# Linear attention feeding a mixture of experts: k's decay product and the first weights' negations on GpSimd

### What is the reference?

```python
f = 1.0 / (1.0 + np.exp(-f_logit))          # B, H, S, D = 4, 8, 768, 48
for t in range(S):
    state = f[:, :, t, :, None] * state + np.einsum('bhd,bhe->bhde', k[:, :, t], v[:, :, t])
    y[:, :, t] = np.einsum('bhd,bhde->bhe', q[:, :, t], state)

x = y.transpose(0, 2, 1, 3).reshape(3072, 384)
logits = x @ w_gate                          # 8 experts, 384 tokens each, highest logit first
out[mask] = np.maximum(x[mask] @ w1[e], 0.0) @ w2[e]
h = out @ w_in                               # 384 -> 2048
return (h * np.cos(h)) @ w_out               # 2048 -> 384
```

### Which lines change?

GpSimd computes kt in VectorE's place, after the scan `b` of the same chunk. ScalarE calls tanh two chunks ahead at an earlier place in its list, and the decay ahead of the copy of `u`. ScalarE no longer negates the 24 pieces during attention; GpSimd negates those columns behind attention in three instructions, each ahead of the adding transfer that needs it. Weight pieces come one per chunk, where the first batch brought two per chunk, and the last three are issued at the end. v is held and read without its padding from 48 to 64 columns, y has three buffers in place of two, and TensorE multiplies five 128x128 identities ahead of the first and last chunk's `at` times v of a batch.

```diff
-    FILL = 0
+    FILL_EDGE = 5
-        vin = sb("vin", [P, SLOTS, H, DP], where=big)
+        vin = sb("vin", [P, SLOTS, H, D], where=big)
-        y = sb("y", [P, 2, DM], where=big)
+        y = sb("y", [P, SLOTS, DM], where=big)
 # SyncE
                     sp.wait_ge(qt_done, n - SLOTS + 1)
+                    sp.wait_ge(kt_done, n - SLOTS + 1)
                     load_qk(n, s, D)
...
-                    if first:
-                        load_piece(n - SLOTS, c - SLOTS)
-                    else:
-                        sp.wait_ge(w_first_hi, n - NC + 1)
-                    load_piece(n, c)
+                    load_piece(n - SLOTS, (c - SLOTS) % NC)
                 if last:
+                    for p in range(NT - SLOTS, NT):
+                        load_piece(p, p % NC)
 # GpSimd
+                s = n % NC % SLOTS
+                pool.wait_ge(qk_loaded[s], n // NC * (32 * NC // SLOTS) + 32 * (n % NC // SLOTS + 1))
+                if n > 0:
+                    pool.wait_ge(a_done, 2 * n)
+                nc.gpsimd.tensor_tensor(kt[:, n % 2, :, :], zqk[:, s, 2], after[:, :, 1:C + 1], ALU.mult).then_inc(kt_done, 1)
...
+            def negated(start, end, own):
+                pool.wait_ge(w_first_hi, end // HALF_PIECE)
+                nc.gpsimd.tensor_scalar(w_lo[:, start:end], w_hi[:, start:end].bitcast(F32), -1.0, None, ALU.mult).then_inc(w_first_neg, 1)
+                pool.wait_ge(w_first_neg, own)
             pool.wait_ge(b_done, NT)
-            pool.wait_ge(w_neg, COL_IN // HALF_PIECE)
+            negated(0, COL_W2, 1)
             add_1(0)
+            negated(COL_W2, COL_IN, 2)
             add_2(0)
-            pool.wait_ge(w_neg, OUT_FROM)
+            negated(COL_IN, COL_OUT, 3)
             nc.gpsimd.dma_start(w_lo[:, COL_IN:COL_OUT], wfirst_dram[:, COL_IN:COL_OUT], accum_op=ALU.add, max_dma_last_dim=6144).then_inc(w_in_lo, 16)
 # ScalarE
+                    if ahead and older:
+                        half_tanh(bi + (c + 2) // NC, (c + 2) % NC)
                     if splitting:
                         piece_loaded(bi, c)
                         round_piece(n - PIECE_LAG)
...
                     if older:
                         y_over(bi if c > 0 else bi - 1, (c - 1) % NC, n - 1)
+                        if ahead:
+                            decay(bi + (c + 2) // NC, (c + 2) % NC)
...
-                    if splitting:
-                        act.wait_ge(w_first_hi, n - PIECE_LAG + 1)
-                    if not last or c < NC - 2:
-                        tanh(bi + (c + 2) // NC, (c + 2) % NC)
-                    if splitting:
-                        negate_piece(n - PIECE_LAG)
 # VectorE
-                nc.vector.tensor_tensor(kt[:, c % 2, :, :], zqk[:, c % SLOTS, 2], after[:, :, 1:C + 1], ALU.mult).then_inc(kt_done, 1)
 # TensorE
-                if not final:
-                    for i in range(FILL):
+                if not final and c in (0, NC - 1):
+                    for i in range(FILL_EDGE):
                         nc.tensor.matmul(pt[:, 0:P], ident[:], ident[:], start=True, stop=True)
...
+                    pe.wait_ge(kt_done, n + 1)
                     pe.wait_ge(qt_done, n + 1)
```

More of the change, by code:

```diff
@@ L11, with build @@
 AX = mybir.AxisListType
-def build(nc, q_dram, k_dram, v_dram, f_dram, wg_dram, zqk_dram, vpad_dram, wfirst_dram, w12_dram, out_dram):
+def build(nc, q_dram, k_dram, v_dram, f_dram, wg_dram, zqk_dram, vrow_dram, wfirst_dram, w12_dram, out_dram):
     P = 128
@@ L312, in build @@
         v_loaded = [sem(f"v_loaded{i}") for i in range(SLOTS)]
-        y_stored = [sem(f"y_stored{i}") for i in range(2)]
+        y_stored = [sem(f"y_stored{i}") for i in range(SLOTS)]
         ready = sem("route_consts")
@@ L361, in build @@
         w_neg = sem("w_neg")
+        w_first_neg = sem("w_first_neg")
         w1_lo = sem("w1_lo")
@@ L435, in values @@
         def values(n):
-            return vpad_dram[bass.ds(n, 1)].rearrange("o t h d -> (o t) h d")
+            return vrow_dram[bass.ds(n, 1)].rearrange("o t h d -> (o t) h d")
         def piece(p):
@@ L466, in redo_act @@
             with act.If(ok < 1):
-                for s in range(2):
-                    act.wait_ge(y_stored[s], 8 * NT)
+                for s in range(SLOTS):
+                    act.wait_ge(y_stored[s], 16 * NT // SLOTS)
                 with act.Fori(1, GROUPS + 1) as g:
@@ L587, in body @@
                     if not first or c >= STORE_LAG:
-                        store_y(n - STORE_LAG, (c - STORE_LAG) % 2)
-                    if first:
-                        load_piece(n - SLOTS, c - SLOTS)
-                    else:
-                        sp.wait_ge(w_first_hi, n - NC + 1)
-                    load_piece(n, c)
+                        store_y(n - STORE_LAG, (c - STORE_LAG) % SLOTS)
+                    load_piece(n - SLOTS, (c - SLOTS) % NC)
                 if last:
+                    for p in range(NT - SLOTS, NT):
+                        load_piece(p, p % NC)
                     sp.wait_ge(y_done, NT - SLOTS)
@@ L597, in body @@
                     for n in range(NT - STORE_LAG, NT):
-                        store_y(n, n % 2)
+                        store_y(n, n % SLOTS)
             batches(sp, body)
@@ L768, in gather @@
                                                  in_offset=bass.IndirectOffsetOnAxis(ap=idx[:, col:col + 1], axis=0)).then_inc(gathered[t], 16)
-            for s in range(2):
-                pool.wait_ge(y_stored[s], 8 * NT)
+            for s in range(SLOTS):
+                pool.wait_ge(y_stored[s], 16 * NT // SLOTS)
             pool.wait_ge(idx_set, 1)
             gather(0)
-            pool.wait_ge(w_neg, FIRST_PIECES)
+            pool.wait_ge(w_neg, FIRST_PIECES - OUT_FROM)
             nc.gpsimd.dma_start(w_lo[:, COL_OUT:COLS], wfirst_dram[:, COL_OUT:COLS], accum_op=ALU.add, max_dma_last_dim=6144).then_inc(w_out_lo, 16)
@@ L779, in _ @@
                     gather(e + 1)
-                    pool.wait_ge(w_neg, FIRST_PIECES + EXPERT_PIECES * e + EXPERT_PIECES // 2)
+                    pool.wait_ge(w_neg, FIRST_PIECES - OUT_FROM + EXPERT_PIECES * e + EXPERT_PIECES // 2)
                     add_1(e + 1)
-                    pool.wait_ge(w_neg, FIRST_PIECES + EXPERT_PIECES * (e + 1))
+                    pool.wait_ge(w_neg, FIRST_PIECES - OUT_FROM + EXPERT_PIECES * (e + 1))
                     add_2(e + 1)
@@ L792, in _, with half_tanh @@
         def _(act):
-            def tanh(bi, c):
+            def half_tanh(bi, c):
                 z = zqk[:, c % SLOTS, 0]
@@ L796, in tanh, with decay @@
                 nc.scalar.activation(z, z, ACT.Tanh, scale=0.5).then_inc(tanh_done, 1)
+            def decay(bi, c):
+                z = zqk[:, c % SLOTS, 0]
                 n = bi * NC + c
@@ L812, in y_over @@
                 act.wait_ge(y_turned, n + 1)
-                if not isinstance(n, int) or n >= 2:
-                    act.wait_ge(y_stored[c % 2], bi * (8 * NC) + 16 * (c // 2))
-                nc.scalar.copy(y[:, c % 2, :].rearrange("p (j n) -> p j n", j=NP), yl[:, :, 0:2 * D]).then_inc(y_copied, 1)
+                if not isinstance(n, int) or n >= SLOTS:
+                    act.wait_ge(y_stored[c % SLOTS], bi * (16 * NC // SLOTS) + 16 * (c // SLOTS))
+                nc.scalar.copy(y[:, c % SLOTS, :].rearrange("p (j n) -> p j n", j=NP), yl[:, :, 0:2 * D]).then_inc(y_copied, 1)
                 nc.scalar.copy(l_parts[:, bass.ds(n, 1)].rearrange("p o j e -> p (o j) e"), yl[:, :, 2 * D:2 * D + E]).then_inc(l_kept, 1)
@@ L838, in _ @@
             for c in range(2):
-                tanh(0, c)
+                half_tanh(0, c)
+                decay(0, c)
             def body(bi, first, last):
@@ L847, in body @@
                     splitting = not first or c >= PIECE_LAG
+                    ahead = not last or c < NC - 2
+                    if ahead and older:
+                        half_tanh(bi + (c + 2) // NC, (c + 2) % NC)
                     if splitting:
@@ L860, in body @@
                         nc.scalar.copy(u[:], pu).then_inc(u_copied, 1)
-                    if splitting:
-                        act.wait_ge(w_first_hi, n - PIECE_LAG + 1)
-                    if not last or c < NC - 2:
-                        tanh(bi + (c + 2) // NC, (c + 2) % NC)
-                    if splitting:
-                        negate_piece(n - PIECE_LAG)
+                    if not older:
+                        half_tanh(0, 2)
+                        decay(0, 2)
                 if last:
@@ L871, in body @@
                         act.wait_ge(w_stream[c], 16 * B)
-                    split_pieces(range(NT - PIECE_LAG, NT))
+                    for p in range(NT - PIECE_LAG, NT):
+                        round_piece(p)
             batches(act, body)
@@ L1018, in _ @@
             nc.vector.tensor_copy(seed_pairs, seed_laid[:].bitcast(F32)).then_inc(scans_ready, 1)
```

(9 more changed lines are left out.)

### Where does the old version spend its time?

How to read it: one execution, slowest core, us unless ns; L and a number is a source line. 1 busy time by engine, 2 the same in 40 slices (tenths; PEclk the granted TensorE clock), 3 DMA queues, 4 the chain that set the end, 5 groups by cost and what they waited for, 6 DMA issues and landing times.

```text
span 844.4 us, 15540 instructions
## 1 busy us (share of the span) xinstructions
PE 785.8 (93%) x5614; PEld 759.7 (90%) x5614; DVE 482.7 (57%) x973; ACT 469.6 (56%) x889; POOL 117.3 (14%) x200
## 2 busy tenths in 40 slices
PE   4898988777799999999999999999999999999995
PEld 4777776676699999999999999999999999999995
DVE  7889987777326625551663366156426624561662
ACT  4667866555528724942783386259427724942542
POOL 7422213000300120002012000201110120001001
PEclk9889989899899999999999999999999999999998
DMA  9988974960561814342362416144331714250000
GB/s 213 267 242 252 252 206 121 293 133 2 115 183 59 150 56 150 60 91 82 123 126 66 160 15 135 56 149 81 77 128 68 149 56 149 47 102 29 1 1 29
DMA packets 27801, 98.67 MB, mean 117 GB/s; under 512 B 4400, under 2 KB 7472, under 8 KB 25840
## 3 DMA queue, kind: packets, MB, share of 16 engines
q0 software_dynamic: 8480, 40.90, 23.1%
q1 hardware_dynamic: 19280, 57.24, 22.5%
HBM read 88.68 MB, written 9.44 MB: 116 GB/s over the span
## 4 chain that ended last, share of the span: by engine, by line
PE 76%; DVE 5%; issue 1%; POOL 0%; DMA 0%; ACT 0%; DVEq 0%; POOLq 0%; ACTq 0%
PE ps L1485 24%; PE ps L1487 24%; PE ps L1486 24%; PE ps L1408 2%; PE ps L1480 1%; PE ps L1397 1%; DVE junk L1167 1%; DVE junk L1146 1%; DVE ohl L1241 0%; DMA xg<-x_rows,idx 0%; DVE nth L1108 0%; PE ps L1304 0%; DVE Vx L1118 0%; POOL xg L767 0%; DVE at L1068 0%
## 5 line engine op out<-in xcount | busy, mean ns | idle before, releaser
L1485 PE MATMUL ps<-m_hi,w_hi 128*128 128x384 f32 x384 | 130.7, 340 | 0.2 <-DVE m_lo L1266 0.2
L1487 PE MATMUL ps<-w_hi,h_lo 128*128 128x384 f32 x384 | 129.7, 338 | 0.0
L1486 PE MATMUL ps<-w_lo,h_hi 128*128 128x384 f32 x384 | 129.3, 337 | 0.0
L1486 PE MATMUL ps<-m_lo,w_hi 128*128 128x384 f32 x384 | 129.0, 336 | 0.0
L1487 PE MATMUL ps<-m_hi,w_lo 128*128 128x384 f32 x384 | 129.0, 336 | 0.0
L1485 PE MATMUL ps<-w_hi,h_hi 128*128 128x384 f32 x384 | 128.9, 336 | 0.0
L1253 DVE SCALAR_TENSOR_TENSOR h_lo<-ps,h_hi 128x384 fp32r<-128x384 f32 x64 | 35.7, 557 | 151.7 <-ACT h_hi L938 151.7
L938 ACT ACTIVATE h_hi<-ps 128x384 fp32r<-128x384 f32 x64 | 31.5, 492 | 145.2 <-PE ps L1487 145.2
L1273 DVE TENSOR_TENSOR h_lo<-turn,h_hi 128x384 fp32r<-128x384 f32 x128 | 70.9, 554 | 57.6 <-ACT h_hi L961 57.6
L971 ACT ACTIVATE turn<-ps,quarter 128x384 f32<-128x384 f32 x128 | 73.6, 575 | 46.2 <-PE ps L1487 46.0
L965 ACT ACTIVATE turn<-turn 128x384 f32<-128x384 f32 x128 | 67.5, 527 | 42.4 <-DVE turn L1283 42.4
(11 more groups left out here) (238 smaller groups left out, 1514.8 us busy)
## 6 DMA issues: line engine op xcount, KB each, us to landing
w_lo<-in_w_dram POOLq DMA_DIRECT2D x16, 1536.0 KB, 11.1
w_raw<-in_w_dram SPq DMA_DIRECT2D x14, 1536.0 KB, 6.9
zqk<-in_zqk_dram SPq DMA_DIRECT2D x42, 192.0 KB, 3.8
vin<-in_vpad_dram SPq DMA_DIRECT2D x24, 256.0 KB, 4.1
w_raw<-in_wfirst_dram SPq DMA_DIRECT2D x24, 256.0 KB, 4.7
w_lo<-in_wfirst_dram POOLq DMA_DIRECT2D x2, 3072.0 KB, 25.8
x_rows<-y SPq DMA_DIRECT2D x24, 192.0 KB, 3.9
zqk<-in_zqk_dram SPq DMA_DIRECT2D x42, 96.0 KB, 4.0
```

Source lines behind the costliest of these rows:

```text
L1485: nc.tensor.matmul(out, w[0], x[0], start=first, stop=False)
L1486: nc.tensor.matmul(out, w[0], x[1], start=False, stop=False)
L1487: return nc.tensor.matmul(out, w[1], x[0], start=False, stop=last)
```

### What were the times without the change?

| | |
|---|---|
| median of 3 runs | 843.38 us (840.68 to 848.75) |
| profiled execution | 846.13 us, span 844.4 us |
| TensorE busy | 785.8 us (93%) |
| VectorE busy | 482.7 us (57%) |
| ScalarE busy | 469.6 us (56%) |
| GpSimd busy | 117.3 us (14%) |
| chain that ended last | TensorE 76%, VectorE 5% |

### Did it help?

Change in run time: +3.0%.

The changed kernel takes 868.15 us (median of 4 runs, 867.43 to 870.63) against 843.61 us for the kernel before (4 runs): ratio 1.0302, 95% interval 1.0268 to 1.0336, so about 24.5 us slower. The forecast was 834.5 us, in a range of 826 to 843 us.

What follows compares the result with a forecast made beforehand. VectorE was taken to bound attention; 9.6 us from shorter chunks and 2 us from the first chunks, against 2.5 us allowed for disturbance in the search, gave about -9 us: 834.5 us, range 826 to 843 us.

Steps and rivals of the forecast that it cites:

- TensorE waiting for the scaled k (kt) from GpSimd: Attention: GpSimd's kt slows VectorE or exceeds 2.5 us, losing 0.2 us per chunk; 850 us with the negations.
- I allow 2.5 us: Search: allowance for GpSimd's negations disturbing VectorE's work, where GpSimd was idle before.
- no more than 38 us for 12288 columns: Behind attention: GpSimd's negations, estimated in proportion to its add over 192 columns, early enough for the experts.
- VectorE did bound attention: Attention, 55 to 75 us: VectorE busy 19.35 of 20 us, TensorE 17.90, so VectorE is the limit.
- the 0.4 us forecast: Attention: with kt off VectorE a chunk falls from 5.0 to 4.6 us; 24 x 0.4 = 9.6 us.
- 1.58 us allowed: Attention: at most 1.58 us for GpSimd's kt of 512 columns, in proportion to 0.591 us for 192.
- The scan's wait for f: Attention: calling tanh and decay earlier should take some of the 10.7 us the scan waited.
- 11.6 us: Attention's expected gain: 9.6 us from 24 chunks and 2 us from the first chunks.
- 2 us from the first chunks: First chunks of attention: 2 us gained where two weight pieces per chunk become one.
- kt should seldom be the last to come: Attention: GpSimd's kt fits beside two causal products, 2 x 0.673 us, and qt, which follow the scans.
- the extra matmuls cost little: Batch edges in attention: the added matmuls fall where a chunk has less TensorE work; no size given.

### Why was the prediction wrong?

**The main cause.** The change made the kernel 24.5 us slower because GpSimd's three long negations, 8.0, 8.5 and 16.2 us, ran into the search, where VectorE's chain sets the time. Two short VectorE instructions at its head were held, one until the second negation ended, the other through almost all of the third: a `tensor_scalar` of 192 columns took 7.61 us in place of 0.32 us, and a `tensor_tensor` with both inputs in SBUF 14.92 us in place of 0.36 us, together 21.85 us more. With the negations back on ScalarE, and all the rest of the change kept, the kernel took 845.36 us; with the negations moved alone, it took 874.1 us (one run), and the same two instructions took 8.15 and 14.90 us. The Trainium skill says in "SBUF — State Buffer", section "Who interferes with whom", that VectorE and GpSimd share one pair of SBUF ports under an exclusive lock, taken by VectorE's two-port copies and `tensor_scalar`, and by instructions with two SBUF inputs against a GpSimd that reads SBUF, and that the loser is blocked for the whole of the other's instruction. By that rule these two stop and a reduction with one SBUF input does not; the trace agrees on which instructions stop (7.61 and 14.92 us for the two, while the reduction of 736 columns beside the first negation took 1.47 us, against 1.46 us before); that the hold lasts to the end it bears out for the first alone (0.1 us apart), as the second ended 1.5 us ahead of its negation by GpSimd's rough spans.

**The step that failed.** The prediction gave a slower kernel a chance of 0.10, by TensorE waiting for the scaled k (kt) from GpSimd, at 850 us. It came out slower, but not by that path. The prediction also saw the negations stand beside the search's VectorE work and wrote: "If the two engines disturb each other there, I allow 2.5 us." Those 2.5 us, for which it gives no working, were 21.85 us in two instructions. What happened is a hold of single instructions, whose price is about the rest of the GpSimd instruction that runs. The numbers for that price were at hand: the prediction put GpSimd's work at no more than 38 us for 12288 columns, the change does it in three instructions, and it took 32.7 us. With the same negations cut into 24 instructions the kernel took 854.53 us: the length of one instruction sets most of the price. The other 2.1 us by which the search grew are about the longer transposes on TensorE (18.3 us against 16.3 us), whose granted clock was 0.55, mostly its lower level, from 155 to 175 us, where it was busy for only 5.54 us. After the search 4.0 us more went, with the gather's last transfer at 4.57 us in place of 3.07 us and the first expert's matmuls at 0.32 us in place of 0.17 us for their first 3.5 us. They don't follow from the hold: with the negations alone moved, and the two instructions held as long, this part took 628.3 us, as before. Among the other kernels it took 628.3 to 632.7 us; why is open.

**What held.** VectorE did bound attention, and with kt off it the chunk became shorter by the 0.4 us forecast: ten chunks, from the tenth scan of decays to the twentieth, took 47.9 us in place of 51.9 us, so 4.79 us each in place of 5.19 us. kt took 1.18 us on GpSimd in 22 of 24 chunks (1.51 and 1.59 us in the others), against 1.58 us allowed, and behind the first chunk TensorE waited for it for only 1.0 us up to 140 us. The scan's wait for f fell from 10.7 to 6.0 us.

**Attention's gain was 6.6 us in the profiled executions, not 11.6 us,** and 3.6 us of it came by a path that the prediction does not have: one chunk before took 8.71 us, with TensorE's granted clock at 0.50, its lower level, from 110 to 115 us, behind 5 us in which it was busy for 3.42 us; the same chunk after took 5.12 us, at a clock of 1.00. Between 95 and 135 us the clock fell in both kernels with kt on VectorE and in none of the five with kt on GpSimd; with one trace of each, whether the change brought this isn't shown. Two steps were off. First, the forecast had 2 us from the first chunks, and "kt should seldom be the last to come". But in the first eight chunks GpSimd also prepares the search's constants, and kt stood behind them: the first products began at 13.64 us in place of 9.84 us, and the tenth scan at 60.06 us in place of 58.00 us, so 2.1 us were lost there. No run shows the 2 us. After the first eight chunks TensorE did not wait for kt. With kt ahead of the constants (and the negations on ScalarE) the kernel took 840.88 us in place of 845.36 us. Second, "the extra matmuls cost little" was said of a TensorE with room, and once VectorE was faster, TensorE had none: 20.00 us of 20 from 75 to 95 us, with each of four groups of identities from 75 to 115 us 1.1 to 1.3 us long in the chain that ended last. Without them (and the negations on ScalarE) the kernel took 838.61 us in place of 845.36 us; 2.2 us of that show in attention, and where the rest lies isn't shown.

**What stays open.** With the negations undone the kernel still takes 845.36 us, no less than before, though attention ends 6 us sooner in its trace. That profiled execution is the fastest of its ten (841.46 us), and the profiled one of the kernel before was slower than its median (846.13 against 843.61 us), with stretches at a clock of 0.74 (35 to 55 us) and 0.86 (95 to 115 us) in attention, where the other showed 1.00. So part of the 6 us may lie between these two executions and not between the kernels; one trace of each can't place it.

### What carries over to other kernels?

Before work is moved to an idle GpSimd, ask which VectorE instructions will run beside it and how long one GpSimd instruction is: what stands at stake is up to the whole of that instruction, for each VectorE instruction with two SBUF inputs, or a `tensor_scalar` or copy within SBUF, on the critical path. Long work on GpSimd is best cut small, which here still left the kernel 11 us slower than before, or put where VectorE's instructions read PSUM, as kt was here: the products that VectorE masks from PSUM beside it took 0.677 us, against 0.673 us before. And an engine that is given new work on the critical path carries its old list into it (4.5 us here): look at what stands ahead of the new instruction there, not only at its length.

### What did the runs show of the hardware?

A held instruction looks like a slow one. The same effect shows within attention, in four of the first eight chunks, where GpSimd's kt had slipped beside VectorE's qt, and it goes both ways (the changed kernel's timeline, start and duration):

```profile
42.66 1.18 POOL L738 TENSOR_TENSOR kt<-zqk,after 128x512 f32<-128x512 f32 x1
42.70 1.69 DVE L1060 TENSOR_TENSOR qt<-zqk,b 128x512 f32<-128x512 f32 x1
...
53.80 0.68 DVE L1060 TENSOR_TENSOR qt<-zqk,b 128x512 f32<-128x512 f32 x1
53.93 1.59 POOL L738 TENSOR_TENSOR kt<-zqk,after 128x512 f32<-128x512 f32 x1
```

qt takes 0.68 us alone, and kt 1.18 us. Where kt began first, qt ended 0.55 us after it (44.39 against 43.84 us); where qt began first, kt was the longer one and ended 1.04 us after qt (55.52 against 54.48 us).

A shorter hold sometimes goes with GpSimd's issuing of an adding transfer, 1.3 us each time: two copies of 512 columns beside it took 1.23 us together in place of 0.75 us in the changed kernel, and with the negations back on ScalarE a `tensor_scalar` of 192 columns took 0.62 us in place of 0.26 us (but 0.26 us again in the kernel that leaves the identities out as well). The `tensor_tensor` `eq` beside such an issue in the kernel before took its 0.36 us. No run tested this by itself.

GpSimd's negation costs 2.6 to 2.8 ns per column (7.98 and 8.51 us for 3072), one input or not: no cheaper for a column than its product of two inputs (1.18 us for 512, 2.3 ns), and over twice ScalarE's 0.61 us for 512 (1.2 ns).
